# Two slots of the feed-forward part by plain products of quarters, the first begun in the last attention step

## The diff under test

Slots 0 and 1 no longer use the seven-product scheme. They are made of four tiles each (`tile`), one for every token half and hidden half, a plain product of twelve matmuls of 128x384. They need the quarters of x and of the raw weights (`hi_quarter`, `lo_quarter`, `hi_w_plain`, `lo_w_plain`), and no sums. ScalarE copies each tile to `hsum` (`copy_tile`); VectorE adds nothing there. `tile(0, 0)` is in the last attention step, between the transposes and the values. The quarters (0, 0) and (0, 1) of x are copied in the steps `left == 3` and `left == 2`, the others in the last. Slots 0 and 1 leave no stored weights, so their weights are split in slots 10 and 11 instead, and `pair_of` changes the order of the weight pairs in block 1 (pairs 2, 3, 0, 1, 4 to 7), so that slots 8 and 9 can fetch. Slots 2 to 7 and all of layer 1 are as before. `hsum` and `act_out` get another place in SBUF. The helpers `prod_number`, `copy_number`, `add_number` and `x_number` give the counts for the semaphores.

```diff
--- before.py
+++ after.py
...
+    PLAIN = 2
+    TILES = ((0, 1), (0, 0), (1, 1), (1, 0))
+    W_QUARTER = {(1, 0): 0, (0, 0): 1, (1, 1): 2, (0, 1): 3}
+    X_AT = {(0, 0): X_SLOT[1], (0, 1): X_SLOT[2], (1, 0): X_SLOT[3], (1, 1): X_SLOT[4]}
+    X_FIRST = ((0, 0), (0, 1), (1, 0), (1, 1))
+    X_LATER = (6, 7, 5, 3)
+    RAW = (0, 1) + tuple(range(2, FP)) + (FP + 2, FP + 3) + tuple(range(NB * FP, (NB + 1) * FP))
+    FETCHED = tuple(sl for sl in range(SLOTS) if sl not in RAW)
     NV = 7
...
+        def pair_of(sl):
+            return (2, 3, 0, 1, 4, 5, 6, 7)[sl % FP] if block_of(sl) == 1 else sl % FP
...
+        def prod_number(sl, pos):
+            return len(TILES) * sl + pos if sl < PLAIN else len(TILES) * PLAIN + PROD * (sl - PLAIN) + pos
+        def slot_done(sl):
+            return prod_number(sl + 1, 0)
...
                     at = n * TB + m * P
                     sp.dma_start(out[at:at + P, :], ostage[m]).then_inc(stored[m], 16)
-            keep_w_in(0)
             load_w_in(2)
             for sl in range(SLOTS):
                 if sl % FP == 1 and block_of(sl) > NB:
...
                     load_w_out(sl + 2)
                 if sl + 1 < SLOTS and is_split(sl + 1):
                     keep_w_in(sl + 1)
-                if sl + 3 < SLOTS and is_split(sl + 3):
+                if sl + 3 in RAW:
                     load_w_in(sl + 3)
                 if sl + 2 < SLOTS and not is_split(sl + 2):
                     fetch_w_in(sl + 2)
...
+            def tile(sl, at):
+                r, f = TILES[at]
+                made = prod_number(sl, at)
+                if at == 0:
+                    pe.wait_ge(w_hi[0], w_hi_number(sl) + 1)
+                    if sl == 0:
+                        pe.wait_ge(masked, PAIRS)
+                if made >= 2:
+                    pe.wait_ge(h_copied, made - 1)
+                o = ps_h[:, made % 2, 0:TH]
+                if sl == 0:
+                    pe.wait_ge(x_split, 2 * r + 2)
+                for q, (a, x) in enumerate(((0, 0), (0, 1), (1, 0))):
+                    if at == 0 and a == 1:
+                        pe.wait_ge(w_split[0], sl + 1)
+                    for k in range(2):
+                        for c in range(2):
+                            mm = pe.matmul(o, wc[a][:, sl % 2, W_QUARTER[k, f], c * P:(c + 1) * P], xs[x][:, X_AT[r, k], c, :],
+                                           start=(q == 0 and k == 0 and c == 0),
+                                           stop=(q == 2 and k == 1 and c == 1))
+                mm.then_inc(prod_ready, 1)
             pe.wait_ge(pads_zero, 2)
...
                 turn(n, u, 3)
+                if left == 0:
+                    tile(0, 0)
                 values(n, u)
             pairs(pe, step)
             def product(sl, pos):
...
             for sl in range(SLOTS):
                 units = 0 if sl == 0 else 2 * CH if layer_of(sl - 1) == 0 else NO
-                between = (0, 1, 1, 1, 1, 1, 0)
+                between = (0, 3, 3, 2) if sl < PLAIN else (0, 1, 1, 1, 1, 1, 0)
                 if sl == SLOTS - 1:
                     between = (0, 1, 0, 1, 0, 1, 0)
                 done = 0
-                for pos in range(PROD):
-                    product(sl, pos)
+                for pos in range(len(between)):
+                    if sl >= PLAIN:
+                        product(sl, pos)
+                    elif prod_number(sl, pos) > 0:
+                        tile(sl, pos)
                     for unit in range(done, min(done + between[pos], units)):
                         down(sl - 1, unit)
...
+            def hi_quarter(r, c):
+                act.wait_ge(x_ready, 2 * CH + 1)
+                act.activation(xs[0][:, X_AT[r, c], :, :], x_quarter(0, r, c), ACT.Copy).then_inc(x_hi, 1)
...
+            def hi_w_plain(sl):
+                act.wait_ge(w_loaded[0][sl % 2], 16)
+                if sl == 0:
+                    act.wait_ge(scores_ready, PAIRS)
+                    act.wait_ge(dscores_ready, PAIRS)
+                act.activation(wc[0][:, sl % 2, 0:4, :].rearrange("p k x -> p (k x)"), wstage[sl % 2][:, 0, :],
+                               ACT.Copy).then_inc(w_hi[0], 1)
             def hi_w_in(sl, part):
...
                 if left >= 1:
                     exp_pooled(n1, u1)
                 if left == 1:
-                    hi_x(0, 1)
+                    hi_w_plain(0)
+                if left == 0:
+                    hi_quarter(1, 0)
+                    hi_quarter(1, 1)
                 act.wait_ge(dvalues_ready, i + 1)
                 act.activation(xd[:], ps_xd[:, 0:SD], ACT.Copy).then_inc(xd_copied, 1)
                 if left >= 2:
                     exp_band(n2, u2, first_tiles)
-                if left == 1:
-                    hi_w_in(0, 0)
-                    hi_w_in(0, 1)
+                if left == 3:
+                    hi_quarter(0, 0)
+                if left == 2:
+                    hi_quarter(0, 1)
             pairs(act, step)
             act.wait_ge(sb_loaded, 32)
-            for k in (6, 7, 5, 3):
-                hi_x(0, k)
+            def copy_tile(sl, at):
+                r, f = TILES[at]
+                made = prod_number(sl, at)
+                act.wait_ge(prod_ready, made + 1)
+                act.activation(hsum[:, sl % 2, f, r * TH:(r + 1) * TH], ps_h[:, made % 2, 0:TH],
+                               ACT.Copy).then_inc(h_copied, 1)
             def copy_product(sl):
...
-            for sl in range(SLOTS):
+            copy_tile(0, 0)
+            hi_w_plain(1)
+            copy_tile(0, 1)
+            hi_x(0, 6)
+            copy_tile(0, 2)
+            elu_exp(0, 1)
+            copy_tile(0, 3)
+            hi_g(0, 1)
+            elu_exp(0, 0)
+            hi_w_out(0)
+            copy_tile(1, 0)
+            hi_g(0, 0)
+            hi_x(0, 7)
+            copy_tile(1, 1)
+            hi_x(0, 5)
+            hi_w_in(2, 0)
+            hi_w_in(2, 1)
+            copy_tile(1, 2)
+            hi_w_out(1)
+            elu_exp(1, 1)
+            copy_tile(1, 3)
+            hi_g(1, 1)
+            elu_exp(1, 0)
+            hi_x(0, 3)
...
+            def lo_quarter(r, c):
+                at = X_AT[r, c]
+                dve.wait_ge(x_hi, X_FIRST.index((r, c)) + 1)
+                dve.tensor_tensor(xs[1][:, at, :, :], x_quarter(0, r, c), xs[0][:, at, :, :].bitcast(F32),
+                                  ALU.subtract).then_inc(x_split, 1)
+            def lo_w_plain(sl):
+                dve.wait_ge(w_hi[0], w_hi_number(sl) + 1)
+                dve.tensor_tensor(wc[1][:, sl % 2, 0:4, :].rearrange("p k x -> p (k x)"), wstage[sl % 2][:, 0, :],
+                                  wc[0][:, sl % 2, 0:4, :].rearrange("p k x -> p (k x)").bitcast(F32),
+                                  ALU.subtract).then_inc(w_split[0], 1)
             def sum_w_in(sl):
...
                 if left >= 1:
                     max_pooled(n1, u1)
+                if left == 1:
+                    lo_quarter(0, 0)
+                    lo_quarter(0, 1)
                 if left >= 2:
                     pool_k(n2, u2)
                 if left >= 2:
...
                 if left >= 1:
                     normalise_band(n1, u1)
                     normalise_pooled(n1, u1)
-                if left == 1:
+                if left == 0:
+                    lo_w_plain(0)
+                    lo_quarter(1, 0)
+                    lo_quarter(1, 1)
                     sum_x(0, 5)
-                    sum_x(0, 6)
-                    sum_w_in(0)
-                if left == 0:
-                    lo_w_in(0, 0)
-                    lo_w_in(0, 1)
-                    lo_x(0, 1)
-                    sum_x(0, 7)
                 dve.wait_ge(xd_copied, i + 1)
                 dve.wait_ge(values_ready, i + 2)
                 for bank, (a, z) in enumerate(((0, NTA), (NTA, NT))):
...
                     ins = dve.tensor_tensor(o, ps_x[:, bank, 0:w].rearrange("p (a i) -> p a i", i=POOL), low, ALU.add)
                 ins.then_inc(x_ready, 1)
             pairs(dve, step)
-            lo_x(0, 6)
-            lo_x(0, 7)
-            sum_x(0, 3)
-            lo_x(0, 5)
             def part(sl, r, f):
...
-            for sl in range(SLOTS):
+            lo_w_plain(1)
+            sum_x(0, 6)
+            sum_x(0, 7)
+            lo_x(0, 6)
+            elu_max(0, 1)
+            sum_x(0, 3)
+            lo_g(0, 1)
+            lo_w_out(0)
+            elu_max(0, 0)
+            sum_w_in(2)
+            lo_g(0, 0)
+            lo_x(0, 7)
+            lo_x(0, 5)
+            lo_w_in(2, 0)
+            lo_w_in(2, 1)
+            lo_w_out(1)
+            elu_max(1, 1)
+            lo_g(1, 1)
...
-                if p == 0:
+                if p == 0 or sl == PLAIN:
                     lo_x(blk, 3)
...
```

111 lines of the change are left out of this document (62 added, 49 removed).

## The program it belongs to

```python
scores = np.where(np.abs(pos[:, None] - pos[None, :]) < 4, scale * q @ k.T, -1e9)
x = repeat(softmax(scale * q_d @ k_d.T) @ v_d, 4) + softmax(scores) @ v
h = x @ w_in                                   # layer 0
x = np.where(h > 0, h, np.exp(np.minimum(h, 0)) - 1) @ w_out
h = x @ moe2_w_in                              # layer 1
out = (s * np.maximum(h, 0) ** 2 + b) @ moe2_w_out
```

## Where the time went without the edit

| | us |
|---|---|
| median of 3 runs | 899.07 |
| lowest, highest | 898.59, 900.24 |
| the profiled execution | 901.27 |
| its span, first to last instruction | 899.1 |
| TensorE busy | 861.3 |
| VectorE busy | 625.6 |
| ScalarE busy | 444.1 |
| GpSimd busy | 65.5 |

### Its profile

One profiled execution on the slowest core, in us unless ns is written; L12 is line 12 of the kernel. 1 busy time (PEld: TensorE's weight loads), 2 busy tenths in 40 slices (PEclk: granted clock), 3 DMA queues, 4 the chain that ended last, 5 costly groups with the idle time before them and its releaser, 6 DMA issues.

```text
span 899.1 us, 14861 instructions
## 1 busy us (share of the span) xinstructions
PE 861.3 (96%) x5648; PEld 783.2 (87%) x5648; DVE 625.6 (70%) x987; ACT 444.1 (49%) x919; POOL 65.5 (7%) x84
## 2 busy tenths in 40 slices
PE   6999859999999999999999999999999999999997
PEld 5888748999999999999999898989889889898995
DVE  6899888778775555765666987787755658655553
ACT  7999955555553434644345553444423235332332
POOL 5566500000000000000000000000000000000000
PEclk9999969999999999999999999999999999999999
DMA  8779936453553443434443464545554434544311
GB/s 192 188 192 202 189 129 223 164 200 141 211 188 129 147 164 114 185 129 179 137 160 108 146 228 156 201 145 204 192 195 144 172 109 184 199 166 150 126 62 71
DMA packets 44481, 146.56 MB, mean 163 GB/s; under 512 B 5153, under 2 KB 15233, under 8 KB 44417
## 3 DMA queue, kind: packets, MB, share of 16 engines
q1 hardware_dynamic: 44416, 145.69, 49.7%
HBM read 111.59 MB, written 34.08 MB: 162 GB/s over the span
## 4 chain that ended last, share of the span: by engine, by line
PE 84%; DVE 5%; ACT 5%; issue 3%; POOL 2%; DMA 0%; DVEq 0%; SPq 0%; POOLq 0%; ACTq 0%
PE ps_h L535 37%; PE ps_y L571 22%; PE ps_y L564 21%; ACT prob L601 2%; PE ps_s L433 1%; DVE hsum L976 1%; DVE xs_lo L854 1%; ACT probd L611 1%; PE ps_t L457 1%; DVE prob L803 1%; PE ps_sd L442 1%; POOL v L399 1%; POOL q_half L392 1%; PE ps_xd L486 0%; DMA qbd<-in_qt 0%
## 5 line engine op out<-in xcount | busy, mean ns | idle before, releaser
L976 DVE TENSOR_TENSOR hsum<-hsum,ps_h 128x384 f32<-128x384 f32 x336 | 184.8, 552 | 175.0 <-PE ps_h L535 172.2
L535 PE MATMUL ps_h<-xs_hi,wc_hi 128*128 128x384 f32 x672 | 230.7, 343 | 6.3 <-DVE hsum L976 4.5
L535 PE MATMUL ps_h<-xs_hi,wc_lo 128*128 128x384 f32 x672 | 228.9, 341 | 0.0
L535 PE MATMUL ps_h<-xs_lo,wc_hi 128*128 128x384 f32 x672 | 228.8, 341 | 0.0
L726 ACT ACTIVATE act_out<-act_out,sb 128x768 f32<-128x768 f32 x48 | 49.5, 1031 | 229.4 <-DVE act_out L991 229.4
L535 PEld LDWEIGHTS ps_h<-xs_hi,wc_hi 128*128 128x128 f32 x672 | 127.2, 189 | 18.2 <-DVE xs_lo L854 6.6
L535 PEld LDWEIGHTS ps_h<-xs_lo,wc_hi 128*128 128x128 f32 x672 | 127.5, 190 | 8.6
L535 PEld LDWEIGHTS ps_h<-xs_hi,wc_lo 128*128 128x128 f32 x672 | 127.4, 190 | 0.0
L997 DVE TENSOR_TENSOR g_lo<-act_out,g_hi 128x768 fp32r<-128x768 f32 x96 | 91.6, 954 | 50.6 <-ACT g_hi L737 50.6
L571 PE MATMUL ps_y<-wo_hi,g_hi 128*128 128x512 f32 x288 | 113.8, 395 | 1.5 <-ACT xsum L747 1.5
L571 PE MATMUL ps_y<-wo_hi,g_lo 128*128 128x512 f32 x288 | 113.7, 395 | 0.0
(11 more groups left out here) (78 smaller groups left out, 1050.4 us busy)
## 6 DMA issues: line engine op xcount, KB each, us to landing
wc_hi<-wc_kept SPq DMA_DIRECT2D x32, 896.0 KB, 4.6
wc_lo<-wc_kept SPq DMA_DIRECT2D x32, 896.0 KB, 6.5
wstage<-in_w_out SPq DMA_DIRECT2D x48, 512.0 KB, 3.6
wc_kept<-wc_hi SPq DMA_DIRECT2D x16, 896.0 KB, 3.6
wc_kept<-wc_lo SPq DMA_DIRECT2D x16, 896.0 KB, 6.3
wstage<-in_w_in SPq DMA_DIRECT2D x16, 512.0 KB, 7.1
kall<-in_kt SPq DMA_DIRECT2D x16, 288.0 KB, 4.4
qbd<-in_qt SPq DMA_DIRECT2D x32, 144.0 KB, 4.2
```

Source lines behind the costliest of these rows:

```text
L535: mm = pe.matmul(o, wc[a][:, sl % 2, W_SLOT[k], c * P:(c + 1) * P], xs[x][:, X_SLOT[k], c, :], start=(c == 0 and q == 0), stop=(c == 1 and ...
L976: dve.tensor_tensor(part(sl, *out_at), part(sl, *in_at), ps_h[:, (PROD * sl + pos) % 2, 0:TH], op).then_inc(h_added, 1)
```

## A guess before measuring

TensorE, busy 96% of the span, was taken as the bound, with 19.7 us of idle and half clock before slot 2 to win. Slot 2 13.8 us earlier, less 0.4, gave -13.4 from 899.07: 885.7 us, range 883.5 to 890.

## On the chip

Run time went down by 1.2%.

| | before | after |
|---|---|---|
| median (lowest, highest), us | 899.65 (898.59, 900.63), 4 runs | 889.86 (886.90, 891.46), 4 runs |
| profiled execution | 901.27 | 886.90 |
| its span | 899.1 | 885.1 |
| mean granted clock | 0.985 | 0.997 |

The ratio is 0.9876, with a 95% interval of 0.9849 to 0.9903: 9.8 us less at the median. The profiled execution is the fastest of the four. The other three have spans of 887.7 to 889.6 us and mean granted clocks of 0.989 to 0.991. Much of what follows is about these 3 us. The mean clock is only a rough guide to them: in experiment 5 an execution of 885.11 us has 0.992 and one of 887.85 us has 0.994.

What follows compares the result with a forecast made beforehand.

Steps and rivals of the forecast that it cites:

- the prediction's own signs of being wrong: Another low stretch of granted clock, ps_h matmuls waiting for ScalarE's copies, or TensorE idle in slots 9 to 11.
- (a): Attention steps: ScalarE's two early quarter copies add 1.5 us on the path, a larger copy in `left == 1` 0.2 us.
- (c): Last attention step: transposes start at 111.4, the 7.13 us pause goes, first tile ends at 115.75, values at 117.65.
- (b): Attention steps, VectorE beside GpSimd: a wait of 0.7 us before `normalise_band` and 0.5 us before `lo_w_plain(0)`.
- (e): Ahead of the first down unit: a new TensorE wait of 1.7 us for `lo_w_out(0)`, until 129.8.
- (g): Slot 2: VectorE's work ahead of its first addition costs 0.4 us, with 0 and 0.95 as ends.
- (h): Slots 10 and 11 now split raw weights: cost 0, at the other end 0.95 us each.
- Case C: Tiles outside attention wait for ScalarE's copies, plus one low clock stretch: the gain is used up, 901 us; chance 0.02.
- (d): Slots 0 and 1: eight tiles take 16.7 us instead of 14.7, +2.1 us on the path.
- A: Attention part or slots 0 and 1: clock falls once or twice nonetheless, 887 to 890 us, middle 888.5; chance 0.24.
- B: Slots 0 and 1: the helper engines pace them and half of the gain goes, about 892 us; chance 0.06.
- D: The first tile only moves the pause (7 us) and the down unit's wait is 8 us: 899 us; chance 0.02.

Runs made afterwards that it cites:

- experiment 5: On top of Experiment 2, GpSimd instead of ScalarE copies the two early quarters of x, one attention step earlier; 886.35 us, ratio 0.9842.
- Experiment 1: The changed kernel again, no edit: 890.01 us, ratio 0.9893; its repetition on another chip 889.26 us, ratio 0.9872.
- experiment 4: The kernel before, seven products kept, with only the work on slot 0's weights moved out of the last attention step's way; 895.87 us, ratio 0.9962.
- Experiment 2: The changed kernel with `hi_w_out(0)` and `lo_w_out(0)` earlier in their queues; 886.22 us, ratio 0.9858; repeated 887.34 us, ratio 0.9852.
- `pool_warm`: experiment 5 plus matmuls without a use in TensorE's pauses of the last two attention steps; 883.87 us, ratio 0.9817; repeated 884.61 us, ratio 0.9817.
- 6: Fillers, matmuls without a use in TensorE's attention pauses, on top of Experiment 2 (`warm`, 885.48 us) and of experiment 5 (`pool_warm`, 883.87 us).
- `warm`: Experiment 2 plus matmuls without a use in TensorE's pauses of the last two attention steps; 885.48 us, ratio 0.9836.

## Looking back

### Why the prediction came out as it did

The measured median, 889.86 us, lies inside the stated range, 0.1 us under its upper end, and 4.2 us above the stated time. Experiment 1 gave 890.01, just outside. So that it fell inside is in part luck. The sum was right within 1 us, the choice between its cases was not. Of the prediction's own signs of being wrong two came: another low stretch, in two of the three profiles of the changed kernel, and idle time in slot 9.

- **(a), (c), the walk.** The first transposes of the last step were put at 111.4, and start at 110.47; the first tile at 113.65, starts 112.75; values at 115.75, 115.00; the end of slot 1's second tile at 128.1, 127.4; the first down unit at 129.8, 129.20; slot 2 at 142.3, 141.95. The 0.83 us by which this execution was ahead at 95.83 make up these differences and more: counted from there, the first transposes and the first tile come 0.1 us earlier than foreseen, and what follows, up to slot 2, 0.1 to 0.5 us later. The third transposes of the last step waited 0.59 us, a little over the 0.5 allowed. The two copies of ScalarE were put at 1.5 us: from 96.66 to 108.60 the kernel before needs 11.9 us for two steps, the changed one 109.36 - 95.83 = 13.5.

```profile
96.66 0.72 PE L486 MATMUL ps_xd<-probdt,vd 72*64 72x144 f32 x8 [0.43 <-POOL vd L401]
```

  But experiment 4, without these copies, needs 107.35 - 94.55 = 12.8 us for the same two steps, so single profiles fix the price no better than to about a microsecond.
- **(b).** The wait of 0.7 us before `normalise_band` didn't come. VectorE was first and GpSimd stood (`vd` 2.34 us), and in this kernel nobody needed `vd` before 109.3. `lo_w_plain(0)` took 1.57 instead of 1.23 us, 0.3 us of the 0.5 allowed. It did not lose both of GpSimd's instructions, which the prediction priced at up to 1 us: it stood behind the first, and the second, `vd` at 112.84, stood behind it (1.60 us). The wait that didn't come is worth 0.2 us of the walk, by the prediction's own 111.4 instead of 111.2.
- **(e).** 1.7 us foreseen, 1.79 measured, with the cause named: the place of `hi_w_out(0)` behind both exponentials. Experiment 2 moved `hi_w_out(0)` and `lo_w_out(0)` together and took it away.
- **(g).** 0.4 foreseen, 0.36 measured.
- **(h).** The zero was wrong. In slot 9 a product waits 0.49 us for VectorE, whose queue holds the copies of the finished block's results and then the weight sums for slot 10:

```profile
253.01 1.95 DVE L1133 COPY xy<-ps_y 128x512 f32<-128x512 f32 x4 [1.72 <-PE ps_y L629]
254.88 0.95 DVE L1111 SCALAR_TENSOR_TENSOR act_out<-act_out,hsum 128x768 f32<-128x768 f32 x1
255.75 0.42 DVE L1000 TENSOR_TENSOR wsum<-wstage 128x256 f32<-128x256 f32 x1
...
257.22 0.95 DVE L1124 TENSOR_TENSOR g_lo<-act_out,g_hi 128x768 fp32r<-128x768 f32 x1
...
258.69 0.44 PE L600 MATMUL ps_h<-xs_hi,wc_hi 128*128 128x384 f32 x1 [0.49 <-DVE hsum L1103]
```

  The neighbour I took it from, slots 2 to 7, has no such copies in front of it. It is inside the stated ends.
- **The span.** 899.1 - 13.4 = 885.7 foreseen, 885.1 measured, in an execution whose clock stayed at 1.00 behind its first 21 us. The head start of 0.83 us is in it, so the change itself fell 0.2 us short of its sum.
- **Slips in the sums.** The terms of (e) give 129.7 without any overlap, not 129.8 with it. Case C adds up to 885.7 + 13.9 = 899.6, not 901. In (d) the seven-product form takes 14.6, not 14.7 us. None of them moves the forecast by more than 0.1 us.
- **The step that failed** is in the rivals: A (the clock falls nonetheless) had 0.24 and holds most executions. Of the changed kernel's twelve, one has a clock of 0.997, eleven 0.988 to 0.993 and eleven take more than 887.9 us. I weighed the pauses between the products of slots 0 and 1 (1.68 us harmless, 0.95 us harmless) against the one pause of 0.96 us in the attention part after which the clock fell, as if they were of one kind. They don't look it: between runs of dense 128x384 matmuls a pause of 1.67 to 1.79 us did nothing in any of five profiles, and in an attention step the clock fell in a pause of 0.88 to 1.30 us or within 2 us behind it in seven, though not in the profile of the result. Part (a) lengthened one of these pauses (0.38 to 1.12 us, and 0.38 again in experiment 5). That this is why the clock falls isn't shown: it fell in experiments 4 and 5 too, which have none of (a)'s early copies on ScalarE, and the pause of 0.92 us is in the kernel before as well. A low stretch also cost more than the 1.2 us allowed for one in the attention part: 2.0 us for the two of experiment 1, and 47.55 - 44.9 = 2.6 us for the one of its repetition, from the pooled values to slot 2. With A as the likeliest case the number would have been its 888.5, 1.4 us under the measured one.
- **The base.** The profiled execution of the kernel before had a long span, 899.1. Nine others beside experiment 1 had 896.3 to 898.6 us, so the gain between single profiles, 14.0 us, is more than that between medians, 9.8 us, even apart from A.
- **Rivals B, C and D** didn't occur in the profile of the result: no ps_h matmul waits for a ScalarE copy, and the tile in the step waits for nothing.

### What to carry to other kernels

Where one engine's last preparation stands in the queue of a stage that it also serves, look for a form of the first work that needs no preparation, even if it is dearer: here the change, with 2.1 us of extra matmuls in it, bought 9.4 us, and merely moving the preparation 3.5. When small work is slipped into a stage of short matmuls, count the pauses it makes on TensorE and not only its length: behind pauses shorter than those that were harmless between dense matmuls the clock often fell there. And after every change read the new first wait; the 1.8 us ahead of the first down unit came from two lines in the wrong place.

The fastest version that ran is `pool_warm`, 0.9817 of the kernel before, against 0.9872 to 0.9893 for the changed kernel. It holds the edits of experiments 2, 5 and 6.

### What the hardware showed that I had not expected

- In a stage of short matmuls and transposes the clock fell in pauses of 0.9 to 1.3 us or within 2 us behind them, in six of seven profiles without fillers of the changed kernel and its variants, and it did not behind 1.67 to 1.79 us between runs of 128x384 matmuls, in five of five. Neither is a rule: in the profile of the result the short pauses left it at 1.00, and in the kernel before it fell between 128x384 matmuls, behind the pause of 2.13 us that followed one of 1.68. Where the pauses were filled it stayed up in all five profiles. Which part of the stage matters, the transposes or the short matmuls around them, no run here separates.
- The Trainium skill (TensorE: Matmul & The Clock Gate, Part 4: PE-mode transpose) says that the full clock doesn't engage for its transpose mode. Here eight transposes took 1.04 to 1.07 us at a granted clock of 1.00, from 40 us to the last step, and 1.91 us at 1.2 GHz (`warm`, at 104.09): in this kernel the measurement says otherwise.
- A VectorE subtraction of two SBUF tensors and a GpSimd addition didn't run side by side, and whoever was later paid: GpSimd's `vd` took 2.34 instead of 0.72 us behind two subtractions. The Trainium skill (SBUF — State Buffer, on the shared port pair) says so in the same terms, and that issue order decides; the prediction had VectorE pay, and the trace shows GpSimd.
- What is open: why the clock falls in one execution and not in the next behind the same pauses; whether the tile's place shortens a low stretch; what makes the low stretches in the first 40 us, which come and go; and why the time behind the waiting product of slot 2, all at clock 1.00, differs by up to 1.4 us between profiles (736.9 to 738.3).
